# Seven block products in place of eight for h, gate and value in an attention-weighted double feed-forward kernel

### What does this kernel compute?

```python
def _attn_ref(q, k, v, tau):
    qn = q / (np.linalg.norm(q, axis=1, keepdims=True) + 1e-06)
    kn = k / (np.linalg.norm(k, axis=1, keepdims=True) + 1e-06)
    s = kn.transpose(0, 2, 1) @ qn / tau
    s = s - s.max(-1, keepdims=True)
    a = np.exp(s)
    a /= a.sum(-1, keepdims=True) + 1e-09
    return (v @ a).astype(np.float32)

def _moe_ref(x, w_in, w_out):
    h = x @ w_in
    g = np.maximum(0.01 * h, h)
    return (g @ w_out).astype(np.float32)

def _moe2_ref(x, w_gate, w_val, w_out):
    gate = 1.0 / (1.0 + np.exp(-(x @ w_gate)))
    val = x @ w_val
    return (gate * val @ w_out).astype(np.float32)

# out = _moe2(_moe(attn(q, k, v, tau)))
# q, k, v: 1 x 6016 x 256; w_in 256 x 2048, w_out 2048 x 256
# w_gate, w_val 256 x 1536, second w_out 1536 x 256; all float32
```

### What does the change do?

h, gate and value are computed for 2 x 2 blocks: two blocks of 128 features by two halves of a tile's tokens, with the two halves of the 256 channels between them. A set holds the four weight blocks of such a product and four sums of them (S1 = A21 + A22, S2 = S1 - A11, S3 = A11 - A21, S4 = A12 - S2), all split into high and low; each tile also makes four differences of its operand blocks. Seven products follow, five of them into two shared PSUM banks one on top of the other. ScalarE copies a bank out in between, and VectorE adds the copies to what stands in other banks, which gives the four blocks of the result.

The tiles have 1024 tokens in two halves (the first 896), six in all. y and out are computed as before, with the feature pair's eight groups of three matmuls placed between the seven products of the next pair. The two phases of a tile run one after the other. A set is 1 MB and is built once, in the first tile: those of W on VectorE and ScalarE, those of gate and value on GpSimd and ScalarE. Each is stored to DRAM and read again for every later tile into a ring of four slots (20 sets per tile). The loop over tiles is written out.

```diff
+A11, A21, A12, A22, S1, S2, S3, S4 = range(8)
+B11, B21, T2, T3, T1, B22, T4 = range(7)
+OPS = 7
+C11, C22, C12, C21 = range(4)
...
+        scratch = nc.dram_tensor("weight_sets", [SETS, P, 2 * 8 * P], F32, kind="Internal").ap()
...
+            def load_set(s):
+                sp.wait_ge(in_d, 2 * (s - RING + 1))
+                if s < SETS + RING:
+                    sp.wait_ge(slot_stored[s % RING], stores_of(s - RING))
+                sp.dma_start(ring[:, s % RING].rearrange("p h b x -> p (h b x)").bitcast(F32), scratch[s % SETS]).then_inc(slot_in[s % RING], 16)
...
+            def gv_sum(s):
+                n = 4 * (s - NA)
+                pool.wait_ge(raw_in[s % RING], raws_of(s))
+                nc.gpsimd.tensor_tensor(raw_block(s, S1), raw_block(s, A21), raw_block(s, A22), ALU.add).then_inc(gv_sums, 1)
+                nc.gpsimd.tensor_tensor(raw_block(s, S3), raw_block(s, A11), raw_block(s, A21), ALU.subtract).then_inc(gv_sums, 1)
+                pool.wait_ge(gv_sums, n + 1)
+                nc.gpsimd.tensor_tensor(raw_block(s, S2), raw_block(s, S1), raw_block(s, A11), ALU.subtract).then_inc(gv_sums, 1)
+                pool.wait_ge(gv_sums, n + 3)
+                nc.gpsimd.tensor_tensor(raw_block(s, S4), raw_block(s, A12), raw_block(s, S2), ALU.subtract).then_inc(gv_sums, 1)
+            def gv_low(s):
+                pool.wait_ge(gv_hi_done, s - NA + 1)
+                nc.gpsimd.tensor_tensor(slot_lo(s), slot_raw(s), slot_hi(s).bitcast(F32), ALU.subtract).then_inc(gv_built, 1)
...
+            def keep_x(s, bank, count, n):
+                act.wait_ge(bank[0], count + 1)
+                if s > 0:
+                    act.wait_ge(c11_done, s)
+                nc.scalar.activation(snap_x[:, 0:n], ps[:, bank[1], 0:n], ACT.Copy).then_inc(x_kept, 1)
+            def keep_u2(s, bank, count, n):
+                act.wait_ge(bank[0], count + 2)
+                if s > 1:
+                    act.wait_ge(c21_done, s - 1)
+                nc.scalar.activation(snap_u2[:, s % 2, 0:n], ps[:, bank[1], 0:n], ACT.Copy).then_inc(u2_kept, 1)
+            def keep_u4(s, bank, count, n):
+                act.wait_ge(bank[0], count + 3)
+                if s > 0:
+                    act.wait_ge(c22_done, s)
+                nc.scalar.activation(snap_u4[:, 0:n], ps[:, bank[1], 0:n], ACT.Copy).then_inc(u4_kept, 1)
...
+            def a_step(i, p):
+                s, n, bank, count = set_a(i, p), half(i), (in_a, BANK_A), 4 * pair_a(i, p)
+                if p == 0 and i > 0:
+                    high_b(i - 1, NB - 1, C12)
+                keep_x(s, bank, count, n)
+                if p == 0 and i > 0:
+                    high_b(i - 1, NB - 1, C21)
+                keep_u2(s, bank, count, n)
+                high_a(i, p, C11)
+                keep_u4(s, bank, count, n)
+                if i == 0 and p + 2 < NA:
+                    W_copy(p + 2)
+                keep_c12(i, p)
+                high_a(i, p, C22)
+                high_a(i, p, C12)
+                high_a(i, p, C21)
...
+            def y_operands(i):
+                n = half(i)
+                def copy(to, m, c, t):
+                    act.wait_ge(y_out, 4 * i + 2 * t + c + 1)
+                    return nc.scalar.activation(to, ps[:, acc_bank(c, t), 0:n], ACT.Copy)
+                copy(y_b11[:, 0:n], B11, 0, 0).then_inc(y_kept, 1)
+                copy(y_hi[:, B11, 0:n], B11, 0, 0).then_inc(y_hi_done, 1)
+                copy(y_hi[:, B21, 0:n], B21, 1, 0).then_inc(y_hi_done, 1)
+                copy(y_b12[:, 0:n], B22, 0, 1).then_inc(y_kept, 1)
+                for m, step in ((T2, 2), (T3, 4), (T1, 4)):
+                    act.wait_ge(y_step, 4 * i + step)
+                    nc.scalar.activation(y_hi[:, m, 0:n], y_f[:, m, 0:n], ACT.Copy).then_inc(y_hi_done, 1)
+                copy(y_hi[:, B22, 0:n], B22, 1, 1).then_inc(y_hi_done, 1)
+                nc.scalar.activation(y_hi[:, T4, 0:n], y_f[:, T4, 0:n], ACT.Copy).then_inc(y_hi_done, 1)
...
+            def sum_c11(s, to, n):
+                dve.wait_ge(x_kept, s + 1)
+                dve.wait_ge(in_b, s + 1)
+                nc.vector.tensor_tensor(to[:, C11, 0:n], ps[:, BANK_B, 0:n], snap_x[:, 0:n], ALU.add).then_inc(c11_done, 1)
+            def sum_c22(s, to, n):
+                dve.wait_ge(u4_kept, s + 1)
+                dve.wait_ge(in_d, 2 * s + 1)
+                nc.vector.tensor_tensor(to[:, C22, 0:n], ps[:, BANK_D, 0:n], snap_u4[:, 0:n], ALU.add).then_inc(c22_done, 1)
+            def sum_c21(s, to, n):
+                dve.wait_ge(u2_kept, s + 1)
+                dve.wait_ge(in_d, 2 * s + 2)
+                nc.vector.tensor_tensor(to[:, C21, 0:n], ps[:, BANK_D, 0:n], snap_u2[:, s % 2, 0:n], ALU.add).then_inc(c21_done, 1)
+            def leaky(i, p, b):
+                n, pair, s = half(i), pair_a(i, p), set_a(i, p)
+                g = g_f[:, pair % 2, b, 0:n]
+                if b == C12:
+                    dve.wait_ge(c12_kept, NA * i + p + 1)
                 else:
...
-            def step_a(i, f):
-                n = tokens(i)
-                t, hi, lo = (hbuf[:, (f + H_SHIFT) % T_SLOTS, 0:n], g_hi[:, f % G_SLOTS, 0:n], g_lo[:, f % G_SLOTS, 0:n])
-                dve.wait_ge(h_scaled, FA * i + f + 1)
-                nc.vector.tensor_tensor(t, ps[:, H + f % 2, 0:n], t, ALU.max).then_inc(g_done, 1)
-                dve.wait_ge(g_done, FA * i + f + 1)
-                if not first_tile(i) or f >= G_SLOTS:
-                    dve.wait_ge(y_mm, FA * i + f + 1 - G_SLOTS)
-                nc.vector.tensor_copy(hi, t).then_inc(g_hi_done, 1)
-                dve.wait_ge(g_hi_done, FA * i + f + 1)
-                nc.vector.tensor_tensor(lo, t, hi.bitcast(F32), ALU.subtract).then_inc(g_split, 1)
...
+                    dve.wait_ge({C11: c11_done, C22: c22_done, C21: c21_done}[b], s + 1)
+                nc.vector.scalar_tensor_tensor(g, g, 0.01, g, ALU.mult, ALU.max).then_inc(leak, 1)
...
+            def a_step(i, p):
+                s, n, pair = set_a(i, p), half(i), pair_a(i, p)
+                g = g_f[:, pair % 2]
+                if p > 0:
+                    low(pair - 1, C21, n)
+                elif i > 0:
+                    end_b(i - 1, NB - 1)
+                if p == 1 and i > 0:
+                    turn_out(i - 1, 0, 1)
+                    turn_out(i - 1, 1, 1)
+                g_free(dve, pair)
+                sum_c11(s, g, n)
+                leaky(i, p, C11)
+                if p == 0 and i > 0:
+                    low(pair - 1, C12, half(i - 1))
+                    low(pair - 1, C21, half(i - 1))
+                low(pair, C11, n)
+                sum_c22(s, g, n)
+                leaky(i, p, C22)
+                if i == 0 and p + 2 < NA:
+                    W_sum(p + 2)
+                if p == 0 and i > 0:
+                    turn_out(i - 1, 0, 0)
+                    turn_out(i - 1, 1, 0)
+                leaky(i, p, C12)
+                low(pair, C22, n)
+                sum_c21(s, g, n)
+                leaky(i, p, C21)
+                low(pair, C12, n)
+                if i == 0 and p + 2 < NA:
+                    W_low(p + 2)
...
+            def y_operands(i):
+                n = half(i)
+                def lower(m, source):
+                    dve.wait_ge(y_hi_done, OPS * i + m + 1)
+                    nc.vector.tensor_tensor(y_lo[:, m, 0:n], source, y_hi[:, m, 0:n].bitcast(F32),
+                                            ALU.subtract).then_inc(y_lo_done, 1)
+                low(pair_a(i, NA - 1), C21, n)
+                lower(B11, ps[:, acc_bank(0, 0), 0:n])
+                lower(B21, ps[:, acc_bank(1, 0), 0:n])
+                dve.wait_ge(y_kept, 2 * (i + 1))
+                nc.vector.tensor_tensor(y_f[:, T1, 0:n], y_b12[:, 0:n], y_b11[:, 0:n], ALU.subtract).then_inc(y_step, 1)
+                dve.wait_ge(y_out, 4 * (i + 1))
+                dve.wait_ge(y_step, 4 * i + 1)
+                nc.vector.tensor_tensor(y_f[:, T2, 0:n], ps[:, acc_bank(1, 1), 0:n], y_f[:, T1, 0:n],
+                                        ALU.subtract).then_inc(y_step, 1)
+                dve.wait_ge(y_step, 4 * i + 2)
+                nc.vector.tensor_tensor(y_f[:, T4, 0:n], ps[:, acc_bank(1, 0), 0:n], y_f[:, T2, 0:n],
+                                        ALU.subtract).then_inc(y_step, 1)
+                dve.wait_ge(y_step, 4 * i + 3)
+                lower(T2, y_f[:, T2, 0:n])
+                nc.vector.tensor_tensor(y_f[:, T3, 0:n], ps[:, acc_bank(1, 1), 0:n], y_b12[:, 0:n],
+                                        ALU.subtract).then_inc(y_step, 1)
+                dve.wait_ge(y_step, 4 * (i + 1))
+                lower(T3, y_f[:, T3, 0:n])
+                lower(T1, y_f[:, T1, 0:n])
+                lower(B22, ps[:, acc_bank(1, 1), 0:n])
+                lower(T4, y_f[:, T4, 0:n])
...
+            def multiply(bank, s, blk, operand, n, start=False, stop=False):
```

(188 more changed lines are left out.)

851 lines of the change are left out of this document (488 added, 363 removed).

### What did one profiled run look like?

The page is one execution under the profiler, slowest core; times in us unless marked ns, Lnnn a source line. Parts: engine busy times, 40 slices in busy tenths (PEclk is TensorE's granted clock), DMA queues, the critical chain, the costliest instruction groups (busy, mean ns, idle before and its releaser), DMA issues.

```text
span 1196.6 us, 14517 instructions
## 1 busy us (share of the span) xinstructions
PE 1170.1 (98%) x5218; PEld 966.6 (81%) x5218; DVE 724.5 (61%) x1162; ACT 288.8 (24%) x476; POOL 77.9 (7%) x63
## 2 busy tenths in 40 slices
PE   8788999999999999999999999999999999999997
PEld 7767888888888888888888888888888888888886
DVE  6699666555655655655655655655655565565543
ACT  7754212112212212211211211211211221221110
POOL 6576000000000000000000000000000000000000
PEclk9889999999999999999999999999999999999999
DMA  9922001000100100100100100100100010010011
GB/s 313 305 72 71 1 1 31 1 1 4 31 0 0 35 0 0 35 0 0 35 0 0 35 0 0 35 0 0 35 0 0 8 27 0 0 18 1 1 18 18
DMA packets 67337, 33.89 MB, mean 28 GB/s; under 512 B 50672, under 2 KB 66288, under 8 KB 67312
## 3 DMA queue, kind: packets, MB, share of 16 engines
q1 hardware_dynamic: 67312, 33.56, 10.9%
HBM read 27.39 MB, written 6.16 MB: 28 GB/s over the span
## 4 chain that ended last, share of the span: by engine, by line
PE 90%; DVE 4%; issue 2%; POOL 1%; DMA 1%; ACT 1%; SPq 0%; DVEq 0%; POOLq 0%
PE ps L664 30%; PE ps L666 30%; PE ps L665 30%; POOL kq_split L339 1%; DVE g_hi L585 1%; DMA w_in_raw<-in_moe_w_in_dram 1%; DVE W_hi L645 1%; DVE W_lo L647 1%; DVE hbuf L581 1%; DVE g_lo L587 1%; DMA kq<-in_q_dram 0%; ACT w_in_hi L390 0%; DVE vT_lo L568 0%; SPq L266 0%; SPq L267 0%
## 5 line engine op out<-in xcount | busy, mean ns | idle before, releaser
L581 DVE TENSOR_TENSOR hbuf<-ps,hbuf 128x512 f32<-128x512 f32 (+1 forms) x192 | 130.2, 678 | 186.8 <-ACT hbuf L430 186.6
L430 ACT ACTIVATE hbuf<-ps 128x512 f32<-128x512 f32 (+1 forms) x192 | 113.4, 591 | 535.6 <-PE ps L666 531.0
L595 DVE TENSOR_TENSOR sbuf<-ps,sbuf 128x512 f32<-128x512 f32 (+1 forms) x144 | 97.9, 680 | 205.5 <-PE ps L666 205.5
L438 ACT ACTIVATE sbuf<-ps 128x512 f32<-128x512 f32 (+1 forms) x144 | 84.9, 589 | 304.4 <-PE ps L666 304.3
L664 PE MATMUL ps<-g_hi,wo_hi 128*128 128x512 f32 (+1 forms) x384 | 151.9, 396 | 6.1 <-DVE g_lo L587 5.9
L664 PE MATMUL ps<-vT_hi,W_hi 128*128 128x512 f32 (+1 forms) x384 | 150.4, 392 | 1.3 <-DVE hbuf L581 1.3
L666 PE MATMUL ps<-vT_lo,W_hi 128*128 128x512 f32 (+1 forms) x384 | 149.6, 390 | 0.0
L665 PE MATMUL ps<-g_hi,wo_lo 128*128 128x512 f32 (+1 forms) x384 | 148.8, 388 | 0.0
L666 PE MATMUL ps<-g_lo,wo_hi 128*128 128x512 f32 (+1 forms) x384 | 148.8, 387 | 0.0
L665 PE MATMUL ps<-vT_hi,W_lo 128*128 128x512 f32 (+1 forms) x384 | 148.0, 386 | 0.0
L587 DVE TENSOR_TENSOR g_lo<-hbuf,g_hi 128x512 fp32r<-128x512 f32 (+1 forms) x192 | 139.7, 728 | 6.6
(11 more groups left out here) (94 smaller groups left out, 1448.2 us busy)
## 6 DMA issues: line engine op xcount, KB each, us to landing
kq<-in_k_dram SPq DMA_DIRECT2D x23, 256.0 KB, 4.5
kq<-in_q_dram SPq DMA_DIRECT2D x23, 256.0 KB, 5.1
v_sq<-in_v_dram SPq DMA_DIRECT2D x44, 128.0 KB, 2.9
out_dram<-out_sq SPq DMA_DIRECT2D x44, 128.0 KB, 2.7
w_in_raw<-in_moe_w_in_dram SPq DMA_DIRECT2D x2, 1024.0 KB, 10.7
wo_raw<-in_moe_w_out_dram SPq DMA_DIRECT2D x1, 2048.0 KB, 12.2
wg_raw<-in_moe_w_gate_dram SPq DMA_DIRECT2D x1, 1536.0 KB, 15.8
wv_raw<-in_moe_w_val_dram SPq DMA_DIRECT2D x1, 1536.0 KB, 6.4
```

The lines of the kernel that those rows point to most:

```text
L430: nc.scalar.activation(hbuf[:, (f + H_SHIFT) % T_SLOTS, 0:n], ps[:, H + f % 2, 0:n], ACT.Copy, scale=0.01).then_inc(h_scaled, 1)
L438: nc.scalar.activation(sbuf[:, j % S_SLOTS, 0:n], ps[:, GATE, 0:n], ACT.Sigmoid).then_inc(sig_done, 1)
L581: nc.vector.tensor_tensor(t, ps[:, H + f % 2, 0:n], t, ALU.max).then_inc(g_done, 1)
L595: nc.vector.tensor_tensor(t, ps[:, VAL, 0:n], t, ALU.mult).then_inc(p_done, 1)
```

### How long did it take before?

| | before |
|---|---|
| time, median of 3 runs | 1197.54 us (1197.35 to 1200.06) |
| profiled execution, span | 1196.6 us |
| TensorE busy | 1170.1 us (98%), 5218 matmuls |
| weight loads on TensorE busy | 966.6 us (81%) |
| VectorE busy | 724.5 us (61%), 1162 instructions |
| ScalarE busy | 288.8 us (24%), 476 instructions |
| GpSimd busy | 77.9 us (7%), 63 instructions |
| HBM read, written | 27.39 MB, 6.16 MB |

### What did the forecast say?

The prediction took TensorE to bound the kernel and summed 1197.5 - 81 (matmuls) + 38 (turns) + 13 (next tile's operands) + 14 (GpSimd) = 1181.5 us. It predicted 1181 us, range 1148 to 1224.

### Faster or slower?

The edit cost 0.8% of the run time.

The new kernel takes 1208.04 us (median of 4 runs, 1204.07 to 1209.18) against 1197.9 us for the kernel before: the ratio is 1.008, with a 95% interval of 1.0066 to 1.0093. The forecast was 1181 us.

A forecast was written before the change was run, and what follows sets the result against it.

The forecast's parts named there:

- 81 us, all on the path: Over 11.75 tiles of 512 tokens, 30 fewer matmuls each at 0.229 us remove 81 us from TensorE's path.
- the copies hide behind other matmuls: ScalarE's copies of a bank, 0.60 us each, mostly hide behind two groups of three matmuls (1.4 us).
- 6.3 us at each turn: Where the phases meet, an estimated loss of 6.3 us at each of six turns, 38 us.
- eight operations to do first: After the last y matmul VectorE runs about eight operations of 0.69 us before releasing the first gate bank.
- 13 us for the next tile's operands: Making the next tile's operands crowds VectorE and adds 13 us.
- 14 us for GpSimd disturbing VectorE in the first tile: GpSimd works through the whole first tile and slows VectorE's low parts, adding 14 us.
- Building W costs about as much as before: Building W costs about the 22 us of before, so the sum has no added term for it.
- The way to slower that the prediction named: Products into a shared bank wait for each copy: 1 us in each of 120 sets gives about 1300 us, a third 1222.

The follow-up runs named there:

- all three changes: New kernel with reordered turns, first-phase setup copies behind bank copies, gate and value low parts on VectorE (high parts earlier on ScalarE): 1159.29 us, ratio 0.9677 to the kernel before.

### Why was the prediction wrong?

The forecast was 1181 us, faster by 1.4%; the kernel took 1208 us, slower by 0.8%. **The main cause: what the seven products save is given back in TensorE's waits for the other engines, at the six turns between the phases and all through the first tile, and in the low clock behind the waits.** TensorE was busy 46.9 us less than in the kernel before and idle 55.6 us more (82.1 against 26.5 us). More than half of the loss comes from the order in which ScalarE and VectorE work their programs and from GpSimd's part in building the weight sets: with the same arithmetic, and only order and the engine for the sets' low parts changed, the kernel took 1159.3 us, 48.7 us less and 3.2% under the kernel before. Reckoned against the 81 us that the matmuls taken out were forecast to save, 91 us had been given back; where the other 42 us are is only known in part.

- **"The matmuls taken out are worth 81 us, all on the path."** Sized too high. With one product of each set done twice the kernel took 62.0 us longer, not 81. In a full tile of 1024 tokens the doubled products cost 12.5 of their 13.7 us, in the first tile 2.1 of about 12 us, as other engines set the pace there and the extra products kept the clock higher.
- **"In the middle of a phase the copies hide behind other matmuls."** Right for h: 385 matmuls in 89.3 us, 0.232 us each, against 0.229 before. Also right that the traffic needn't be counted: with 98 MB of the 160 MB of traffic gone the kernel took 1209.0 us.
- **"6.3 us at each turn, since VectorE has eight operations to do first, and 13 us for the next tile's operands."** The place was right and the size a little low. The full tiles take 183.7 us each against 187.2 before, 17.5 us less in all five where the matmuls came to 68.7 us less, so 51 us were given back; the forecast had 44.5 us for these five. The forecast's eight operations of VectorE are part of it: they still held TensorE 7.5 us at the five full tiles' turns when the order was changed. But the larger part was not seen: at a turn ScalarE's copy of the finished bank stood behind four high parts of y's operands, TensorE idled 3.5 us, and the granted clock fell to the lower level after it. With that copy and VectorE's first sum moved ahead the kernel took 1189.3 us; with the order left and the wait filled with matmuls of no use it took 1200.6 us, so 7.4 us of the loss were clock, a term that the sum didn't have.
- **"14 us for GpSimd disturbing VectorE in the first tile."** This is the step that failed: the forecast had this term and one turn as the whole loss of the first tile, 20.3 us, and put TensorE's waits for copies and weight sets there at nothing. Start, first tile and end together became 27.6 us longer, although about 12 us of matmuls had gone: about 40 us given back. In the first phase ScalarE's copies of the shared bank stood behind setup work, and TensorE waited 18.0 us for them; with the setup moved behind the first copy the kernel took 1189.2 us, 18.8 us less. In the second phase TensorE stood still until gate and value sets were built that pass from GpSimd to ScalarE and back; with their low parts on VectorE the kernel took 1193.4 us, 14.6 us less. The disturbance itself was real: in the second phase VectorE's operations took some 14 us longer in all than with the low parts on VectorE, and two waits of TensorE of 2.8 us came from single ones. How much of the 14.6 us is disturbance and how much the wait for the sets stays open.
- **"Building W costs about as much as before."** Not separately tested. The first product starts at 60.5 us and in the kernel before at 74.4, but most of the building then lies inside the first tile, whose first phase takes 109.5 us for 896 tokens against 89.3 us for the 1024 of a full one. So the 27.6 us are what is left after a start that is 13.9 us earlier.
- **The way to slower that the prediction named**, copies exposed in each of the 120 sets, is not what happened. The steps of h in the full tiles lose about 1.5 us in 89. The waits for the first copies of a bank come to 37.6 us, but in 14 places, with 5.6 us for the longest.

Phases in turn have a price of their own. The kernel before, changed in nothing but that, took 1244.1 us, 46 us more over its 12 tiles. The forecast was right to look for the loss at the turn, but a turn was priced as VectorE's chain alone.

The five full tiles were forecast to gain 24.2 us and gained 17.5 us; the rest was forecast to lose 8.0 us and lost 27.6 us. Those 6.7 and 19.6 us make up the 26 us between forecast and result. With all three changes some 6 us of every full tile still go in its second phase (91.2 us for 373 matmuls at 0.229 us), and the first tile's two phases still take 183.5 us, of which matmuls at full clock would fill some 155 (732 at 0.20 us and 72 at 0.12 us). How these losses divide was not tried.

### What carries over to other kernels?

When a change trades matmuls for handoffs between engines, price each handoff from the moment when its input is ready to the moment when the engine gets to it, through everything ahead of it in that engine's program, not by the duration of the operation or by the engine's load. Do that for the first tile and for every turn of phase before the steady middle: that is where one-off work stands in front of the urgent copy. A wait of TensorE can have a second price behind it, the lower clock of the matmuls that follow. Putting the copy that TensorE needs next ahead of work that is merely due cut the one and removed the other at the full tiles' turns here. And when work moves onto GpSimd, look in the trace for operations of VectorE that start beside it and take longer: they count where TensorE waits for what stands behind them.

### What did the runs show of the hardware?

- The granted clock fell after a wait of 3.5 us: the matmuls after it were 0.43 us apart for 512 columns instead of 0.23, and the clock read 0.91 and 0.75 in the two stretches of 5 us. Small matmuls in the wait (42 recorded in 5 us where there had been 6) held it at 1.00. After the change of order TensorE waited 0.4, 1.1 and 0.5 us at the second tile's turn, and the clock stayed at 1.00 without them.
- Shorter waits did not always leave the clock up. With all three changes TensorE waited 1.2, 1.0 and 1.8 us at the first tile's turn, between 154.8 and 161.2 us, and the clock read 0.64 and 0.68 in the two stretches of 5 us from 159 us on.
- Doing the low part of a set of 1024 columns took VectorE 1.2 to 1.4 us on average, and GpSimd 2.4 to 2.7 us.
- Where GpSimd's low part of a set (2.35 us) and a VectorE operation with two inputs in SBUF started within 0.1 us of each other, the VectorE operation took 2.85 us for 512 columns instead of 0.69. VectorE's sums with one input in PSUM took 0.61 to 0.63 us for 448 columns in the same phase, as in the kernel with the low parts on VectorE.
- 98 MB less traffic on 16 DMA engines changed nothing that the spread lets one see in a kernel of 1208 us (1209.0).
